# Fused attention and mixture of experts: first tile in two halves of four heads, and a new order of work on three engines

**Trace summary.** How to read it: one execution, slowest core, us unless ns; L and a number is a source line. 1 busy time by engine, 2 the same in 40 slices (tenths; PEclk the granted TensorE clock), 3 DMA queues, 4 the chain that set the end, 5 groups by cost and what they waited for, 6 DMA issues and landing times.

```text
span 420.8 us, 10614 instructions
## 1 busy us (share of the span) xinstructions
PE 400.0 (95%) x2622; PEld 327.5 (78%) x2623; DVE 254.0 (60%) x802; ACT 200.3 (48%) x530; POOL 148.9 (35%) x228
## 2 busy tenths in 40 slices
PE   6969999999989999999999999999999999999981
PEld 5757888887878677788888888888888888888871
DVE  5646767698987678656676335627655567323220
ACT  1847787877667625543345153305554334111110
POOL 7547898825642433122222222211223211122210
PEclk9899999999999999999999999999999999999997
DMA  9998999995410113676666417605656760111100
GB/s 159 195 298 203 245 253 247 266 239 130 103 51 27 50 28 100 227 250 223 205 186 213 167 50 243 224 25 161 197 194 214 238 223 25 50 50 39 50 25 16
DMA packets 80971, 64.08 MB, mean 152 GB/s; under 512 B 63726, under 2 KB 63726, under 8 KB 80944
## 3 DMA queue, kind: packets, MB, share of 16 engines
q1 hardware_dynamic: 73600, 52.19, 46.2%
q0 software_dynamic: 3520, 10.76, 7.9%
q10 hardware_dynamic: 3824, 0.80, 1.1%
HBM read 54.29 MB, written 10.23 MB: 153 GB/s over the span
## 4 chain that ended last, share of the span: by engine, by line
PE 82%; SPq 4%; DVE 4%; issue 3%; POOL 2%; DMA 1%; ACT 1%; DVEq 0%; POOLq 0%
PE ps L1423 54%; PE ps L1285 6%; PE ps L1258 6%; PE ps L1443 4%; SPq L360 4%; PE ps L1296 3%; PE ps L1230 3%; PE ps L1266 3%; PE ps L1416 2%; DMA raw<-in_moe_w 1%; DVE weights_sb L1162 1%; POOL probsT L587 1%; DVE ps L871 1%; DVE probs L884 1%; PE ps L1342 0%
## 5 line engine op out<-in xcount | busy, mean ns | idle before, releaser
L1423 PE MATMUL ps<-weights_sb,rowsT_hi 128*128 (+1 forms) x336 | 107.8, 402 | 0.9 <-DVE weights_sb L1162 0.9
L1423 PE MATMUL ps<-weights_sb,hiddenT_hi 128*128 x320 | 98.6, 389 | 1.2 <-DVE hiddenT_lo L1142 1.2
L809 ACT ACTIVATE hidden<-ps 128x512 f32<-128x512 f32 x20 | 11.9, 597 | 142.3 <-PE ps L1423 142.3
L1162 DVE TENSOR_TENSOR weights_sb<-raw,weights_sb 128x1024 f32 (+1 forms) x56 | 67.2, 1221 | 15.4 <-issue 13.1
L1423 PEld LDWEIGHTS ps<-weights_sb,rowsT_hi 128*128 128x128 f32 x336 | 61.1, 188 | 14.8 <-issue 1.5
L646 POOL DMA_INDIRECT out<-y_sb,dst_now x20 | 20.2, 1008 | 148.1 <-DVE y_sb L1169 148.1
L1423 PEld LDWEIGHTS ps<-weights_sb,hiddenT_hi 128*128 128x128 f32 x320 | 60.0, 188 | 14.1 <-issue 1.4
L1423 PE MATMUL ps<-weights_sb,rowsT_lo 128*128 (+1 forms) x168 | 66.2, 394 | 0.0
L1423 PE MATMUL ps<-weights_sb,hiddenT_lo 128*128 x160 | 62.4, 390 | 0.0
L1142 DVE TENSOR_TENSOR hiddenT_lo<-ps,hiddenT_hi 128x512 fp32r<-128x512 f32 x40 | 25.8, 687 | 58.1 <-ACT hiddenT_hi L813 58.1
L798 ACT ACTIVATE weights_sb<-raw 128x1024 f32 (+1 forms) x56 | 56.6, 1067 | 0.0
(11 more groups left out here) (177 smaller groups left out, 615.1 us busy)
## 6 DMA issues: line engine op xcount, KB each, us to landing
raw<-in_moe_w SPq DMA_DIRECT2D x64, 512.0 KB, 4.4
q_rows<-in_q SPq DMA_DIRECT2D x16, 256.0 KB, 5.8
v_rows<-in_v SPq DMA_DIRECT2D x16, 256.0 KB, 6.2
x_rows<-x_sb SPq DMA_DIRECT2D x16, 256.0 KB, 4.3
k_rows<-in_k SPq DMA_DIRECT2D x14, 256.0 KB, 6.4
k_rows<-in_k ACTq DMA_DIRECT2D x2, 256.0 KB, 7.2
v_rows<-in_v SPq DMA_DIRECT2D x4, 128.0 KB, 5.6
v_front<-in_v SPq DMA_DIRECT2D x4, 128.0 KB, 6.4
```

The costliest lines, as they stand in the source:

```text
L1162: vec.tensor_tensor(weights_sb[:, slot, 2 * layer + 1, part].rearrange("p s n -> p (s n)"), raw[:, j, :], weights_sb[:, slot, 2 * layer, p ...
L1423: ins = te.matmul(dst, left[a], right[c], start=first and n == 0, stop=last and n == 2)
```

**Old kernel.**

- time, median of 3 (lowest to highest): 420.14 us (419.81 to 422.93)
- the profiled execution's own time, its span: 422.48 us, 420.8 us
- TensorE matmuls busy: 400.0 us (95%)
- VectorE, ScalarE, GpSimd busy: 254.0, 200.3, 148.9 us
- TensorE's granted clock, 20 to 29 us: 1.00
- the same, 29 to 33.8 us: 0.64
- the same, 10 to 20 us: 0.86
- busy share of the DMA engines, 33.8 to 95 us: 1.0 or more
- last matmul of the attention, first tile of the loop: about 147 us, 169.6 us

**Reference program.**

```python
B, H, S, D = (4, 8, 576, 64); window = 128; scale = 1/8
scores = scale * q @ k.T + slope[h] * (-|i - j|), kept where 0 <= i - j < 128
attn   = softmax(scores); x = (attn @ v) as rows [2304, 512]
logits = x @ w_gate                      # [2304, 8]
expert_idx = argmax(logits); gate_w = softmax(logits)[expert_idx]
disp[e, slot] = x[i]                     # first come, up to capacity 576 per expert
y   = relu(disp @ w1[e]) @ w2[e]         # w1 [8, 512, 1024], w2 [8, 1024, 512]
out[i] = gate_w[i] * y[expert_idx[i], pos[i]] if kept, else 0
```

**Modification.** The first unit's q and k are loaded in two halves of four heads each by SyncE and ScalarE (eight transfers instead of four), transposed in halves into separate banks, copied by ScalarE and VectorE in halves, and the first half is scored before the second half of k is transposed. VectorE waits for one mask instead of two before the first bias table, and builds the front table in halves between other work. ScalarE starts the loads of the gate's weights behind the copies of the first q, and takes the first exponents ahead of the copy of unit 1's q. GpSimd splits its weight pieces from step 4 on instead of step 2, and SyncE's reloads behind them move by one unit. The gather of the first rows moves from the end of its step to behind the masked copy of the next. The second layer takes, for each half of the hidden values, the eight matmuls with the high part first and then the four with the low part, and waits for the two parts separately. TensorE reads the number of tiles a little earlier.

```diff
--- before.py
+++ after.py
@@ -264,6 +264,12 @@
         consts_done = sem("consts_done")
         pool_step = sem("pool_step")
         wg_landed = sem("wg_landed")
+        first_q_landed = sem("first_q_landed")
+        first_k_landed = sem("first_k_landed")
+        first_q_turned = sem("first_q_turned")
+        first_k_turned = sem("first_k_turned")
+        first_qT_ready = sem("first_qT_ready")
+        first_kT_ready = sem("first_kT_ready")
         q_turned = sem("q_turned")
         k_turned = sem("k_turned")
         qT_ready = sem("qT_ready")
@@ -414,9 +420,11 @@
 
             sp.sem_inc(rows_stored, RING)
 
-            for dst, src, signal in ((q_rows, q, q_landed), (k_rows, k, k_landed)):
-                sp.dma_start(dst[0:HALF, 0, :].rearrange("p (h d) -> p h d", h=H),
-                             src[0, :, 0:HALF, :].rearrange("h s d -> s h d")).then_inc(signal[0], 16)
+            for quad, signals in enumerate(((first_q_landed, first_k_landed), (q_landed[0], k_landed[0]))):
+                own = slice(QUAD * quad, QUAD * quad + QUAD)
+                for dst, src, signal in ((q_rows, q, signals[0]), (k_rows, k, signals[1])):
+                    sp.dma_start(dst[0:HALF, 0, DH * own.start:DH * own.stop].rearrange("p (h d) -> p h d", h=QUAD),
+                                 src[0, own, 0:HALF, :].rearrange("h s d -> s h d")).then_inc(signal, 16)
             load_q(1)
             load_q(2)
             load_v(0)
@@ -464,7 +472,7 @@
                 if u > 0:
                     stored(u - 1)
                 for layer in range(2):
-                    j = u - 1 - CHUNKS * layer
+                    j = u - 2 - CHUNKS * layer
                     if 0 <= j < CHUNKS:
                         sp.wait_ge(w_split[layer], j + 1)
                         load_raw(1 - layer, layer, j)
@@ -607,14 +615,14 @@
                     u = b * TI + kk // 2
                     if kk >= 2:
                         keep_later(b, kk)
+                    if b == 1 and kk == FIRST_INVERTED + 1:
+                        gather_first()
                     if kk % 2 == 1 and u + 1 < UNITS and (u + 1) % TI > 0:
                         step_v(u + 1)
-                    if b == 0 and kk >= 2:
-                        split_weights(kk - 2)
+                    if 0 <= b * STEPS + kk - 4 < 4 * CHUNKS:
+                        split_weights(b * STEPS + kk - 4)
                     if b == 1 and 5 <= kk < FIRST_ROUTED[1]:
                         place_in_columns(0, 2 * (kk - 5), GROUPS[0][1] if kk == 8 else 2 * (kk - 4))
-                    if b == 1 and kk == FIRST_INVERTED:
-                        gather_first()
             place_in_columns(1, *GROUPS[1])
             place_in_columns(2, BY_DVE, UNITS)
 
@@ -750,24 +758,34 @@
                     if last and kk == FIRST_ROUTED[1] + 3:
                         gate_exps(1, *GROUPS[1])
 
-            for dst, src, signal in ((q_rows, q, q_landed), (k_rows, k, k_landed)):
-                act.dma_start(dst[HALF:P, 0, :].rearrange("p (h d) -> p h d", h=H),
-                              src[1, :, 0:HALF, :].rearrange("h s d -> s h d")).then_inc(signal[0], 16)
+            for quad, signals in enumerate(((first_q_landed, first_k_landed), (q_landed[0], k_landed[0]))):
+                own = slice(QUAD * quad, QUAD * quad + QUAD)
+                for dst, src, signal in ((q_rows, q, signals[0]), (k_rows, k, signals[1])):
+                    act.dma_start(dst[HALF:P, 0, DH * own.start:DH * own.stop].rearrange("p (h d) -> p h d", h=QUAD),
+                                  src[1, own, 0:HALF, :].rearrange("h s d -> s h d")).then_inc(signal, 16)
             for u in (1, 2):
                 own = pieces(u)[0][1]
                 act.dma_start(k_rows[:, u, :].rearrange("p (h d) -> p h d", h=H),
                               k[0, :, own, :].rearrange("h s d -> s h d")).then_inc(k_landed[u], 16)
             act.wait_ge(ident_done, 1)
             nc.scalar.activation(mins[:, 0, 0:1], ident[:, 0:1], ACT.Exp)
+
+            def first_qT(quad, bank):
+                act.wait_ge(*((first_q_turned, 1) if quad == 0 else (q_turned, 1)))
+                nc.scalar.activation(qT[:, 0, 2 * quad:2 * quad + 2, :],
+                                     bank[:, 0:2 * P].rearrange("p (c s) -> p c s", c=2), ACT.Copy,
+                                     scale=-(DH ** -0.5)).then_inc(first_qT_ready if quad == 0 else qT_ready, 1)
+
+            first_qT(0, turn_ps)
+            first_qT(1, ps[:, 5, :])
             act.wait_ge(eye_ready, 1)
             for part in range(2):
                 act.dma_start(eye_wg[DH * part:DH * part + DH, :, P + E * part:P + E * part + E],
                               w_gate.rearrange("(c t p) e -> t p c e", t=2, p=DH)[part]).then_inc(wg_landed, 16)
             act.dma_start(cap_raw[:, :], capacity.broadcast_to([P, 2])).then_inc(wg_landed, 16)
-            turned_q(0, 0)
+            exps(0, 0)
             turned_q(0, 1, ps[:, 5, :])
             copy_front(0, 0)
-            exps(0, 0)
             batch(0, first=True)
             batch(1, last=True)
             copy_mix(1, STEPS - 1)
@@ -1055,7 +1073,7 @@
 
             vec.memset(v_front[0:HALF, :], 0.0).then_inc(v_front_zeroed, 1)
             link(vec.memset(eps[:, :], 1e-9))
-            dve.wait_ge(masks_done, 2)
+            dve.wait_ge(masks_done, 1)
             for h in range(H):
                 last = vec.scalar_tensor_tensor(out=bias_joint[:, h, :], in0=rel[:, :],
                                                 scalar=2.0 ** (-8.0 * (h + 1) / H), in1=mask_joint[:, :],
@@ -1065,17 +1083,30 @@
             vec.scalar_tensor_tensor(out=distance[:, :], in0=later[:, :], scalar=float(P), in1=rel[:, :],
                                      op0=ALU.mult, op1=ALU.add).then_inc(distance_ready, 1)
             dve.wait_ge(distance_ready, 1)
-            for h in range(H):
-                last = vec.scalar_tensor_tensor(out=bias_front[:, h, :], in0=distance[:, :],
-                                                scalar=2.0 ** (-8.0 * (h + 1) / H), in1=mask_front[:, :],
-                                                op0=ALU.mult, op1=ALU.add)
-            link(last)
-            turned_k(0, 0, probsT_ps)
+
+            def make_front(quad):
+                for n in range(QUAD):
+                    h = head(quad, n)
+                    last = vec.scalar_tensor_tensor(out=bias_front[:, h, :], in0=distance[:, :],
+                                                    scalar=2.0 ** (-8.0 * (h + 1) / H), in1=mask_front[:, :],
+                                                    op0=ALU.mult, op1=ALU.add)
+                link(last)
+
+            def first_kT(quad, bank):
+                dve.wait_ge(*((first_k_turned, 1) if quad == 0 else (k_turned, 1)))
+                vec.tensor_copy(kT_joint[:, 2 * quad:2 * quad + 2, :],
+                                bank[:, 0:2 * P].rearrange("p (c s) -> p c s", c=2)
+                                ).then_inc(first_kT_ready if quad == 0 else kT_ready, 1)
+
+            first_kT(0, probsT_ps)
+            make_front(0)
+            first_kT(1, ps[:, 6, :])
             for odd in range(2):
                 bias_minimum(0, 0, odd)
-            turned_k(0, 1, ps[:, 6, :])
+            make_front(1)
             for odd in range(2):
                 bias_minimum(0, 1, odd)
+            turned_k(0, 1, ps[:, 6, :])
             batch(0, first=True)
             dve.wait_ge(consts_done, CONSTS)
             batch(1, last=True)
@@ -1240,13 +1271,13 @@
                 pe.wait_ge(k_landed[u % RING], landed(u))
                 turn(k_rows, u, k_turned, bank)
 
-            def score(b, kk):
+            def score(b, kk, first=False):
 
 
                 i, quad = divmod(kk, 2)
                 u = b * TI + i
-                pe.wait_ge(qT_ready, u + 1)
-                pe.wait_ge(kT_ready, u + 1)
+                pe.wait_ge(*((first_qT_ready, 1) if first else (qT_ready, u + 1)))
+                pe.wait_ge(*((first_kT_ready, 1) if first else (kT_ready, u + 1)))
                 if i > 0 and place[i] == 0:
                     pe.wait_ge(front_ready, 2 * b + (i > FULL) + 1)
                 for n in range(2):
@@ -1398,15 +1429,29 @@
 
             def fill_early(n):
                 for _ in range(n):
-                    te.transpose(turn_ps[:, 0:P], ident[:, :], ident[:, :])
-
-            fill_early(16)
-            turn_q(0, 0)
-            turn_k(0, 0, probsT_ps)
-            score(0, 0)
+                    te.transpose(ps[:, 6, 0:P], ident[:, :], ident[:, :])
+
+            def turn_first(src, quad, bank, done):
+                for c in range(2):
+                    at = P * (2 * quad + c)
+                    last = te.transpose(bank[:, P * c:P * c + P], src[:, 0, at:at + P], ident[:, :])
+                last.then_inc(done, 1)
+
+            fill_early(12)
+            pe.wait_ge(first_q_landed, 32)
+            turn_first(q_rows, 0, turn_ps, first_q_turned)
```

(31 more changed lines are left out.)

**Effect.** Change in run time: -1.5%.

| | before | after |
|---|---|---|
| time, median (lowest to highest) | 420.53 us (419.81 to 422.93), 6 runs | 414.36 us (414.15 to 414.84), 6 runs |
| ratio | | 0.9848, 95% interval 0.9822 to 0.9873 |
| profiled execution's own time, span | 422.48, 420.8 us | 414.62, 412.9 us |
| TensorE matmuls busy | 400.0 us (95%) | 396.4 us (96%) |
| granted clock, 20 to 29 and 29 to 33.8 us | 1.00, 0.64 | 1.00, 1.00 |

The kernel is 6.2 us faster by the medians. The spans of the two profiled executions differ by 7.9 us: the time of the one of before was 1.95 us over its median, that of the one of after 0.26 us. So the trace of before shows more of a loss than a typical execution of it has.

A forecast was written before the change was run, and what follows sets the result against it. TensorE, 95% busy, was taken to set the time nearly everywhere. Gains of 5.3 us (weight piece), 1.2 us (start) and 1.9 us (gather, last tile) sum to 8.4 us; less 1.4 us leaves 7 us: 413.1 us, range 410.3 to 416.3.

The forecast's parts named there:

- It gives back up to 5.3 us: Steps 3 to 4: with GpSimd's first weight piece two steps later, its transfer has landed; up to 5.3 us back.
- The clock's part: Behind the 3.47 us TensorE wait: clock fell to 0.64, 8.9 us between products; counted within the up to 5.3 us.
- Halves bring the scores 2 us forward; 1.2 us of it stays: Kernel start: scores and exponents some 2 us earlier, later transfers about 1.4 us later; gain taken as 1.2 us.
- I take off 1.4 us for unit 5's q: Unit 5: TensorE, 6 us earlier, can find q not landed (about 30 us, and later now); 1.4 us taken off.
- the prediction's strongest way to a slower kernel: Attention: full DMA engines set the pace, waits lower the clock, ending near 423 us; slower by over 1%: chance 0.02.
- The gather, 1.2 us: At the gather of rows: it held up a masked copy for 1.23 us of TensorE's time, counted as gain.
- The last tile, 0.7 us: Last tile's second layer: of its 1.18 us wait the low part's 0.7 us goes; other tiles have it in time.
- The read of the tile count is hidden behind VectorE's splits: TensorE's earlier read of the tile count: hidden behind VectorE's splits, so no gain was counted.

**Why the prediction was right, and where its terms missed.**

The prediction gave 413.1 us in a range of 410.3 to 416.3 us; the kernel takes 414.36 us, 6.2 us less than before, where 7 us less was forecast. A step is the work on four heads of 128 query rows (a unit), and steps are counted from 0.

**Main cause.** GpSimd's queue is in order, and its first weight piece, whose 512 KB transfer landed only at about 26.3 us, stood in front of the masked copy that TensorE's product of step 3 needs. Moving the pieces two steps later alone takes the kernel before from 421.2 to 417.25 us (ratio 0.9897, interval 0.9853 to 0.9942). Moving only them back in the kernel after takes it from 414.4 to 420.7 us (ratio to before 0.9978). So this one edit carries 3.9 to 6.4 us by the medians, depending on the side from which it is measured. The wait itself was 3.47 us of idle TensorE in the trace of before, and it is gone in every trace with the pieces moved. The rest is worth 2.4 us behind step 4 by the traces (386.9 to 387.1 us from there to the end without it, 384.5 to 384.7 us with it), whether the pieces are moved or not. With the pieces moved it shows in the time: 417.25 us became 414.36 us. With the pieces back it does not (420.73 us): by the same figures a typical execution then lost as much again ahead of step 4. The only trace is of a quicker one (418.08 us), so the cause of that stays open.

**"It gives back up to 5.3 us".** Right in mechanism and, for the traced executions, in size: 8.91 us between the products of steps 3 and 4 became 3.61 us. The 5.3 us were read from an execution 1.95 us slower than the median of 420.53 us, so as a forecast for the median it was an upper bound, as it was called, but was put into the sum in full. Moving the pieces alone measured 3.9 us by the medians, 4.3 us by the ratio. A profile's own time beside the median says how far its largest wait may be typical.

**The clock's part.** The prediction counted the slow stretch behind the wait as part of the stall. That holds for the traced execution: with TensorE kept busy through the wait by transposes without use, the granted clock at 29 to 33.8 us was 1.00 instead of 0.64, and the way from the masked copy to the next product was 1.6 us shorter, in one trace of each. In the kernel after with the pieces put back, the same transposes went with a median of 418.15 us instead of 420.73 us (means 418.67 and 420.17 us). In the kernel before they showed no difference in the times (ratio 0.9989, interval 0.9968 to 1.0010). Its executions come in two kinds, 19 of 32 with mean clocks above 0.986 and times of 419.6 to 420.7 us, 13 with lower clocks and 421.2 to 423.3 us, and the profiled one was of the second. So for the quicker kind the clock was little of the loss, and the forecast had the clock's fall in the sum for all. The Trainium skill, in "TensorE: Matmul & The Clock Gate", Part 1, says that the gate passes half or all of the clock's pulses, and that the number of matmuls that run slow varies from run to run of one kernel. The runs agree: four transposes took 0.66 us where the granted clock was 1.00 and 1.11 us where it was 0.50, and the executions of the kernel before had mean clocks of 0.981 to 0.994.

**"Halves bring the scores 2 us forward; 1.2 us of it stays".** The first half was right (2.3 us), the second was too high. With the old start put back in the kernel after, the time was 414.84 us, 0.5 us more; all four executions lay at 414.8 to 415.5 us, but the interval of the ratio (0.9804 to 0.9890) does not rule out 1.2 us. At step 3 the four traces with the old start stood at 24.89, 25.99, 25.10 and 25.57 us, the four with the new at 24.75, 25.92, 23.66 and 25.60: 0.4 us less on average, with a scatter larger than that. The clock differs between them as well: its mean at 10 to 20 us was 0.67 to 1.00 in the eight traces, 1.00 in that of the kernel after and 0.86 in that of before. In the kernel after the rest of the early scores' 2.3 us went to unit 2's q (1.50 us of waiting) and unit 3's (0.60 us), that were no wait before. Unit 2's q was started 1.3 us later than before (4.60 against 3.27 us), much as the prediction had it, but landed only 0.2 us later (12.07 against 11.90 us). So most of this wait is TensorE arriving earlier, and the prediction looked for such a wait only at unit 5.

**"I take off 1.4 us for unit 5's q".** This term was zero. Unit 5's q landed at 31.74 us (31.41 us before, where the prediction had about 30), and TensorE took it up only at 32.99 us. From step 3 to step 16 the steps of the kernel after take 3.2 to 3.6 us each, with no wait for a transfer. The toll of being early was paid at units 2 and 3, within the first 19 us. Nor did the full DMA engines set the pace, which was the prediction's strongest way to a slower kernel: from step 4 to the gather the lead over the kernel before stayed at 5.44 to 5.45 us.

**The gather, 1.2 us.** It gave 0.77 us by the traces. The step around it went from 5.05 to 4.28 us, not to the usual 3.6 us: with the masked copy out of the way, TensorE waited for VectorE's minima (0.41 us), which come behind the small operations that choose the gather's rows. The wait that was removed had covered another.

**The last tile, 0.7 us.** Measured 0.74 us, and nothing in the other tiles, as forecast: the lead was 7.09 us at the loop's first matmul and still 7.09 us at the last tile's transposes. Neither this part nor the gather's was varied alone; both sizes are differences of the traces.

**"The read of the tile count is hidden behind VectorE's splits".** Wrong; this was worth 0.87 us. The profile of before put TensorE's 0.90 us of idle time there down to VectorE's splits, but the program waits for the last of four, and that ended 0.8 us after TensorE had gone on. From the last product with v to the loop's first matmul it is 24.7 to 24.8 us in the three traces with the late read (the kernel before, that with the pieces moved alone, that with transposes in the wait) and 23.8 to 23.9 us in the five with the early one. The gather's and the second layer's changes came with the early read in those kernels, so the read was not varied alone; but no other part of the change acts between the two points.

The sum in the traces: 0.14 + 5.30 + 0.77 + 0.87 + 0.74 = 7.8 of 7.9 us. The forecast's 5.3 + 1.2 + 1.2 + 0.7 - 1.4 = 7.0 us came near the measured 6.2 us partly because its errors cancelled, and that is luck: the wait's 5.3 us, the start's 1.2 us and the gather's 1.2 us were too high, and against them stood 1.4 us taken off for a wait that did not come and 0.87 us of the read left out.

**What to carry to other kernels.**

On an engine with one queue, work that waits for a transfer must not stand ahead of work that another engine is waiting for; where it can go is read from the time at which the transfer lands. While such a wait stands its end is set by the transfer and not by the work ahead of it, so a gain made there is mostly lost: of two traces with the wait, the one that reached it 2.26 us earlier left it 0.49 us earlier. A wait read from one trace is worth what it cost in that execution; set the execution's own time and mean clock beside the median's before it goes into a sum. When a wait is put down to an engine, look in the program at which of its instructions is waited for, and when that one ended: if it ended after the waiter had gone on, the cause is another, here most likely the read of a register.

**What the runs showed that was not expected.**

- Whether the clock falls in a wait is not settled by the wait's length alone. It stayed up behind idle times of 1.93 us and 1.50 us and fell behind 2.03 us and 1.60 us; what decides between them stays open.
- Fourteen transposes of a 128 by 128 tile in a row took 1.75 us, 0.125 us each, while the twelve at the very start of the kernel after took 2.82 us, 0.235 us each. Why is not shown.
- The scatter became smaller, but not by the wait's removal alone. The kernel before spread from 419.63 to 423.25 us over 38 runs, the kernel after from 414.15 to 414.84 us in six. With the pieces moved alone the wait is gone too, and four runs still spread over 1.9 us (416.33 to 418.20); with one load moved in the kernel after, four spread over 1.3 us (414.28 to 415.62).
